# Windowed attention with sinks ahead of two expert layers: a stacked sink product, and queries and keys prepared for four heads at a time

**Profiler page.** One profiled execution on the slowest core, in us unless ns is written; L12 is line 12 of the kernel. 1 busy time (PEld: TensorE's weight loads), 2 busy tenths in 40 slices (PEclk: granted clock), 3 DMA queues, 4 the chain that ended last, 5 costly groups with the idle time before them and its releaser, 6 DMA issues. The chain is left out here.

```text
span 1093.8 us, 23696 instructions
## 1 busy us (share of the span) xinstructions
PE 1025.9 (94%) x5796; PEld 851.0 (78%) x5797; DVE 519.7 (48%) x1510; ACT 497.9 (46%) x1258; POOL 264.0 (24%) x359
## 2 busy tenths in 40 slices
PE   7999999999759999999999999948999999999996
PEld 5887888878647888888887888737888888888884
DVE  4877767777746363265353663464311133111132
ACT  4777767777515443355352552414322243222242
POOL 3343433333630111113111111111211112111121
PEclk8999989999869999999999999979999999999998
DMA  6334333345139151153233551016511115111110
GB/s 222 128 132 164 128 139 143 117 168 191 59 119 334 44 190 40 40 182 123 102 116 112 187 186 40 30 45 251 187 43 46 42 53 176 49 39 49 39 39 3
DMA packets 45123, 122.88 MB, mean 112 GB/s; under 512 B 6060, under 2 KB 6940, under 8 KB 42016
## 3 DMA queue, kind: packets, MB, share of 16 engines
q1 hardware_dynamic: 36064, 99.44, 26.4%
q0 software_dynamic: 8880, 22.43, 5.8%
q10 hardware_dynamic: 144, 0.60, 0.1%
HBM read 98.86 MB, written 25.46 MB: 114 GB/s over the span
## 5 line engine op out<-in xcount | busy, mean ns | idle before, releaser
L866 PE MATMUL h_ps<-slots,xhi 128*128 (+1 forms) x440 | 181.1, 412 | 5.3 <-DVE xlo L1018 4.9
L866 PE MATMUL y_ps<-slots,hThi 128*128 x440 | 181.3, 412 | 3.9 <-DVE hTlo L1074 3.9
L868 PE MATMUL y_ps<-slots,hTlo 128*128 x440 | 174.9, 397 | 0.0
L867 PE MATMUL y_ps<-slots,hThi 128*128 x440 | 174.6, 397 | 0.0
L867 PE MATMUL h_ps<-slots,xhi 128*128 (+1 forms) x440 | 173.7, 395 | 0.0
L868 PE MATMUL h_ps<-slots,xlo 128*128 (+1 forms) x440 | 173.3, 394 | 0.0
L1074 DVE TENSOR_TENSOR hTlo<-hT_ps,hThi 128x512 fp32r<-128x512 f32 x110 | 70.9, 686 | 179.7 <-ACT hThi L997 179.5
L1018 DVE TENSOR_TENSOR xlo<-x_ps,xhi 128x512 fp32r<-128x512 f32 x57 | 39.4, 691 | 240.0 <-ACT xhi L972 238.7
L966 ACT ACTIVATE hid<-h_ps 128x512 f32<-128x512 f32 x110 | 65.9, 599 | 192.1 <-PE h_ps L868 192.1
L992 ACT ACTIVATE yrow<-y_ps,paybuf 128x512 f32<-128x512 f32 x55 | 37.9, 689 | 218.2 <-PE y_ps L868 218.2
L339 PE MATMUL attn_out<-values,probsT 128*128 128x64 f32 x704 | 100.3, 287 | 8.6 <-DVE probsT L230 5.1
(11 more groups left out here) (173 smaller groups left out, 1721.0 us busy)
## 6 DMA issues: line engine op xcount, KB each, us to landing
staging<-in_w SPq DMA_DIRECT2D x48, 1024.0 KB, 6.7
raw<-in_qk SPq DMA_DIRECT2D x24, 1040.0 KB, 4.9
xin<-bucket SPq DMA_DIRECT2D x57, 256.0 KB, 2.7
values<-in_v SPq DMA_DIRECT2D x24, 256.0 KB, 5.0
bucket<-zeros POOLq DMA_DIRECT2D x10, 264.0 KB, 2.3
bucket<-zeros SPq DMA_DIRECT2D x6, 264.0 KB, 2.1
paybuf<-bucket POOLq DMA_DIRECT2D x55, 8.0 KB, 2.2
consts<-in_consts ACTq DMA_DIRECT2D x1, 584.0 KB, 7.0
```

The lines of the kernel that those rows point to most:

```text
L866: pe.matmul(out, lhs_hi[:, c, :], hi, start=(start and k == 0), stop=False, skip_group_check=True)
L867: pe.matmul(out, lhs_hi[:, c, :], lo, start=False, stop=False, skip_group_check=True)
L868: mm = pe.matmul(out, lhs_lo[:, c, :], hi, start=False, stop=(stop and k == len(chunks) - 1), skip_group_check=True)
```

**Starting point.**

| what | value |
|---|---|
| time, median of 3 runs | 1090.52 us (1090.51 to 1090.9) |
| the profiled execution: its time, its span | 1095.37 us, 1093.8 us |
| TensorE busy over the span | 1025.9 us, 94% |
| VectorE, ScalarE, GpSimd busy | 519.7, 497.9, 264.0 us |
| expert products L866, L867, 128x512 float32r | 412 and 395 ns each (their ends overlap the next) |
| VectorE subtraction of 128x1024 (L724) | 1255 ns |

**Task.**

```python
# attention: q, k, v of shape (4 batches, 8 heads, 768, 64), n_sink 4, window 128
scores = scale * np.matmul(q, k.transpose(0, 1, 3, 2))
is_sink = pos[None, :] < int(n_sink)
rel = pos[:, None] - pos[None, :]
keep = is_sink | ((rel >= 0) & (rel < int(window)))
scores = np.where(keep, scores, -1000000000.0)
a = np.exp(scores - np.max(scores, axis=-1, keepdims=True))
a = a / (np.sum(a, axis=-1, keepdims=True) + 1e-09)
out = np.matmul(a, v)
# then x = out as 3072 rows of 512, and two expert layers, each:
expert_idx = np.argmax(logits, axis=1)      # 8 experts; logits = x @ w_gate (+ bias in the second)
for e in range(E):
    out[mask] = gate_w[mask, None] * (np.maximum(x[mask] @ w1[e], 0.0) @ w2[e])
```

**Modification.** Three things. The sink product: the gathered sinks are stacked three times (96 rows); after the transposition they are rounded by ScalarE to float32r and VectorE turns the middle third into the remainder; the sink values stand as rounded, rounded and remainder, prepared once in step 2; one float32r product of 96 rows replaces the f32 product of 32. The sum plus epsilon and its reciprocal (`invert_sums`) stand in the step of the block's last exponentials plus one, instead of in `normalise` a step later. Rounding and splitting of queries and keys is done for four heads in every second step.

```diff
--- before.py
+++ after.py
@@ -30,6 +30,8 @@
 NBLK = S // P
 PAIRS = H // 2
 STEPS = NBLK * PAIRS
+QUAD = H // 2
+QSTEPS = STEPS // 2
 BAND = NSINK + P
 KEYS = P + NSINK + P
 SIDE = P + NSINK
@@ -119,15 +121,15 @@
     k_hi = sb("k_hi", [P, H, 2, BAND], F32R)
     k_lo = sb("k_lo", [P, H, 2, BAND], F32R)
     values = sb("values", [P, NBLK, D], F32)
-    vsink = sb("vsink", [H * NSINK, B, D], F32)
+    vsink = sb("vsink", [3 * H * NSINK, B, D], F32R)
     probs = sb("probs", [P, 2, H, KEYS], F32)
-    psink = sb("psink", [P, H, NSINK], F32)
+    psink = sb("psink", [P, 3, H, NSINK], F32)
     sums = sb("sums", [P, 2, H], F32)
     denom = sb("denom", [P, H], F32)
     rsum = sb("rsum", [P, H], F32)
     nmax = sb("nmax", [P, 2, 2], F32)
     probsT = sb("probsT", [P, 2, 2, 2, P], F32)
-    sinkT = sb("sinkT", [H * NSINK, P], F32)
+    sinkT = sb("sinkT", [3 * H * NSINK, P], F32R)
     xrow = sb("xrow", [P, 2, ROW], F32)
     xT = sb("xT", [P, DC, P], F32)
     masks = sb("masks", [P, 4, KEYS], BF16)
@@ -152,8 +154,10 @@
     t_ps = [ps(f"turned{i}", [P, 512], F32) for i in range(2)]
     o_ps = ps("attn_out", [P, D], F32)
     m_ps = ps("attn_misc", [P, 512], F32)
-    sink_ps, logit_ps, rank_ps, total_ps = (m_ps[0:H * NSINK, 0:P], m_ps[:, 128:136], m_ps[:, 136:144],
+    sink_ps, logit_ps, rank_ps, total_ps = (m_ps[0:3 * H * NSINK, 0:P], m_ps[:, 128:136], m_ps[:, 136:144],
                                             m_ps[:, 144:152])
+    low, mid, top = (slice(i * H * NSINK, (i + 1) * H * NSINK) for i in range(3))
+    vsink_raw = stream.staging[low, 0:2, :].rearrange("p a (b n) -> p (a b) n", b=2)
 
     raw_loaded = [sem("raw_loaded_even"), sem("raw_loaded_odd")]
     values_loaded = [sem(f"values_loaded{i}") for i in range(NBLK)]
@@ -170,6 +174,10 @@
     pT_act = sem("pT_act")
     pv_done = sem("pv_done")
     sink_turned = sem("sink_turned")
+    sink_hi = sem("sink_hi")
+    vsink_loaded = sem("vsink_loaded")
+    vsink_hi = sem("vsink_hi")
+    vsink_split = sem("vsink_split")
     sink_gathered = sem("sink_gathered")
     sink_ready = sem("sink_ready")
     out_ready = sem("out_ready")
@@ -213,10 +221,10 @@
 
         return i if (c == 1) == (i % 2 == 1 or i == 0) else i - 1
 
-    def parts(j):
+    def quad_parts(j):
 
         i, k, g = of(j)
-        heads = slice(2 * k, 2 * k + 2)
+        heads = slice(2 * k, 2 * k + QUAD)
         both = raw[:, g % 2, :]
         return ((both[:, 0:H * P].rearrange("p (h n) -> p h n", h=H)[:, heads, :], q_parts[:, g % 2, heads, :]),
                 (both[:, H * P:].rearrange("p (h n) -> p h n", h=H)[:, heads, :], k_hi[:, heads, g % 2, :]),
@@ -238,8 +246,8 @@
         def load(i, b):
             if has(b, 4 * (i - 2)):
 
-                sp.wait_ge(q_split, b * STEPS + 4 * (i - 1))
-                sp.wait_ge(k_split, b * STEPS + 4 * (i - 1))
+                sp.wait_ge(q_split, b * QSTEPS + 2 * (i - 1))
+                sp.wait_ge(k_split, b * QSTEPS + 2 * (i - 1))
             sp.dma_start(raw[:, i % 2, :], dram["qk"][bass.ds(b, 1), i].rearrange("a p n -> p (a n)"))\
               .then_inc(raw_loaded[i % 2], 16)
             if has(b, 4 * (i - NBLK)):
@@ -260,8 +268,8 @@
 
         sp.wait_ge(vsink_zero, 1)
         for h in range(H):
-            sp.dma_start(vsink[h * NSINK:(h + 1) * NSINK, :, h * DH:(h + 1) * DH],
-                         dram["vsink"][h * NSINK:(h + 1) * NSINK]).then_inc(small_loaded, 16)
+            sp.dma_start(vsink_raw[h * NSINK:(h + 1) * NSINK, :, h * DH:(h + 1) * DH],
+                         dram["vsink"][h * NSINK:(h + 1) * NSINK]).then_inc(vsink_loaded, 16)
         for i in range(2, NBLK):
             load(i, 0)
         with sp.Fori(1, B) as b:
@@ -278,8 +286,9 @@
     def _(pe):
         def scores(s, b):
             i, k, g = of(s)
-            pe.wait_ge(q_split, b * STEPS + (s + 1))
-            pe.wait_ge(k_split, b * STEPS + (s + 1))
+            if s % 2 == 0:
+                pe.wait_ge(q_split, b * QSTEPS + (s // 2 + 1))
+                pe.wait_ge(k_split, b * QSTEPS + (s // 2 + 1))
             if has(b, s - 2):
                 pe.wait_ge(probs_ready, b * STEPS + (s - 1))
             lo = P if i == 0 else 0
@@ -322,7 +331,8 @@
                 if has(b, 4 * g - 1):
                     pe.wait_ge(logits_out, b * NBLK + g)
                 pe.wait_ge(sink_gathered, b * NBLK + (g + 1))
-                pe.transpose(sink_ps, psink[:, :, :].rearrange("p h n -> p (h n)"), ident).then_inc(sink_turned, 1)
+                pe.transpose(sink_ps, psink[:, :, :, :].rearrange("p r h n -> p (r h n)"), ident)\
+                  .then_inc(sink_turned, 1)
 
         def weigh(j, b):
             i, k, g = of(j)
@@ -343,7 +353,7 @@
             mm.then_inc(pv_done, 1)
             if k == PAIRS - 1:
                 if isinstance(b, int) and b == 0:
-                    pe.wait_ge(small_loaded, 16 * (4 + H))
+                    pe.wait_ge(vsink_split, 1)
                 bb = b + g // NBLK
                 pe.matmul(o_ps[:, :], sinkT[:, :], vsink[:, bass.ds(bb, 1), :].rearrange("p a n -> p (a n)"),
                           start=False, stop=True, skip_group_check=True).then_inc(out_ready, 1)
@@ -406,12 +416,12 @@
         act.dma_start(dram["consts_sb"][:, 0:FIRST_CONST], dram["consts"][:, 0:FIRST_CONST])\
            .then_inc(dram["const_loaded"][0], 16)
 
-        def round_parts(j, b):
+        def round_quad(j, b):
             i, k, g = of(j)
             if k == 0:
                 act.wait_ge(raw_loaded[g % 2], b * (NBLK // 2 * 16) + (g // 2 + 1) * 16)
 
-            (q, q_hi), (keys, keys_hi), _ = parts(j)
+            (q, q_hi), (keys, keys_hi), _ = quad_parts(j)
             nc.scalar.activation(q_hi, q, ACT.Copy, scale=SCALE).then_inc(q_rounded, 1)
             nc.scalar.copy(keys_hi, keys).then_inc(k_rounded, 1)
 
@@ -438,15 +448,20 @@
                 act.wait_ge(sink_turned, b * NBLK + (g + 1))
                 if has(b, 4 * g - 1):
                     act.wait_ge(out_ready, b * NBLK + g)
-                nc.scalar.copy(sinkT[:, :], sink_ps).then_inc(sink_ready, 1)
+                nc.scalar.copy(sinkT[:, :], sink_ps).then_inc(sink_hi, 1)
 
         def step(s, b):
             if has(b, s - 1):
                 out_T(s - 1, b)
             if has(b, s):
                 exps(s, b)
-            if has(b, s + 4):
-                round_parts(s + 4, b)
+            if s % 2 == 1 and has(b, s + 3):
+                round_quad(s + 3, b)
+            if isinstance(b, int) and b == 0 and s == 2:
+                act.wait_ge(vsink_loaded, 16 * H)
+                for rows in (low, mid):
+                    last = nc.scalar.copy(vsink[rows, :, :], vsink_raw)
+                last.then_inc(vsink_hi, 1)
             if s % 4 == 2 and has(b, s - 3):
                 g = (s - 3) // 4
                 act.wait_ge(x_turned, b * NBLK + (g + 1))
@@ -469,8 +484,8 @@
             if piece is not None:
                 stream.split_hi(nc, act, 0, 0, piece)
 
-        for j in range(PAIRS):
-            round_parts(j, 0)
+        for j in range(0, PAIRS, 2):
+            round_quad(j, 0)
         walk(act, step)
 
     @block.vector
@@ -483,7 +498,7 @@
             dve.wait_ge(dram["const_loaded"][1], 16)
             nc.vector.tensor_copy(carry, cst("bucket0"))
             nc.vector.tensor_copy(before, cst("before")).then_inc(setup, 1)
-            dve.wait_ge(small_loaded, 16 * (4 + H))
+            dve.wait_ge(small_loaded, 16 * 4)
             nc.vector.tensor_copy(modalf[:, :], modal[:, :].rearrange("p (g w) -> p g w", w=2)[:, :, 0])\
               .then_inc(dve_own, 1)
             dve.wait_ge(dve_own, 1)
@@ -501,9 +516,9 @@
             dve.wait_ge(dve_own, 4)
 
         def split_q(j, b):
-            (q, q_hi), _, _ = parts(j)
+            (q, q_hi), _, _ = quad_parts(j)
             lower = slice(DH, P)
-            dve.wait_ge(q_rounded, b * STEPS + (j + 1))
+            dve.wait_ge(q_rounded, b * QSTEPS + (j // 2 + 1))
             nc.vector.scalar_tensor_tensor(out=q_hi[lower], in0=q[lower], scalar=SCALE, in1=q_hi[lower].bitcast(F32),
                                            op0=ALU.mult, op1=ALU.subtract).then_inc(q_split, 1)
 
@@ -521,12 +536,19 @@
                 if has(b, j - 2):
                     dve.wait_ge(pv_done, b * STEPS + (j - 1))
                 pair_copy(nc.vector.tensor_copy, j).then_inc(pT_dve, 1)
-
-        def normalise(g, b):
+            if j % 4 == PAIRS - 1:
+                g = j // 4
+                dve.wait_ge(sink_hi, b * NBLK + (g + 1))
+                nc.vector.tensor_tensor(sinkT[mid, :], sink_ps[mid], sinkT[mid, :].bitcast(F32), ALU.subtract)\
+                  .then_inc(sink_ready, 1)
+
+        def invert_sums(g, b):
             dve.wait_ge(probs_ready, b * STEPS + 4 * g + 4)
             nc.vector.tensor_scalar(denom[:, :], sums[:, g % 2, :], 1e-9, None, ALU.add).then_inc(norm_own, 1)
             dve.wait_ge(norm_own, b * 2 * NBLK + (2 * g + 1))
```

(26 more changed lines are left out.)

**Effect.** The edit cost 4.1% of the run time.

| kernel | time, median | all runs |
|---|---|---|
| before | 1090.51 us | 1089.1 to 1090.9 |
| changed | 1135.24 us | 1133.45 to 1136.82 |

The ratio is 1.0409, with a 95% interval from 1.039 to 1.0429: the kernel is 44.7 us slower, and the forecast range (1095 to 1119 us) does not hold it. The profiled execution of the changed kernel took 1134.03 us (span 1132.5), 38.7 us more than the profiled one of before. The expert layers are as they were: from the first expert product to the end 774.0 us, against 773.4 before. All of the difference lies in the attention.

A forecast was written before the change was run, and what follows sets the result against it. The prediction took TensorE to set the pace in the attention: 1090.5 us, less 19 for the sink product, plus 35 for the late gather, plus 5 at the start, about 1111, stated as 1108 us, range 1095 to 1119.

The forecast's parts named there:

- the mechanism of the forecast: On GpSimd the gather of the sinks stands behind the same step's key split, so TensorE waits: about +40 us.
- TensorE sets the pace, the other engines have slack: In the attention TensorE is busy 97.62 of 100 us, VectorE 74.23, ScalarE 68.10; only TensorE's gains and waits count.
- the 14 us that the forecast leaves as net gain: Without the late gather's loss: about -19 us from the sink product in 24 blocks, about +5 us at the start.
- The shorter sink product saves 0.8 us a block: On TensorE the sink product falls from about 1.05 us to about 0.25 us, in 24 blocks about -19 us.
- The gather comes about 2 us late: At a block's end TensorE's sink transposition starts late, mean 1.7 us, 24 times: about +40 us, perhaps 5 replacing old waits.
- The sink values cost 5 us at the start: Once, at step 2, ScalarE copies 32x2,048 twice, VectorE waits and subtracts: about +5 us.
- At the lower clock TensorE's own work hides most of it: Of the some 2 us delay of TensorE's sink transposition, most is hidden at lower clock; mean taken as 1.7 us.
- the forecast's sum: For the whole kernel: 1090.5 - 19 + 35 + 5, about 1111 us.
- Since waits seldom add up in full: TensorE's waits seldom add up in full, so the forecast was stated as 1108 us instead of about 1111.

**Why the prediction was wrong.**

**The main cause** of the 44.7 us (1090.51 to 1135.24 us, ratio 1.0409) is one place in GpSimd's list: the gather of the sinks stands behind the key split of the same step, and that waits for ScalarE's rounding of the same step. TensorE stands still for it 20 times in 24 blocks, 33.3 us instead of 1.9 us, and is granted half its clock (1.2 instead of 2.4 GHz) for 91 us of the attention instead of 27. With only these two operations exchanged in the changed kernel the time is 1092.56 us, ratio 0.9995, with waits of 2.0 us and 21 us at half clock. So their order alone is worth 43 to 45 us. That was the mechanism of the forecast, and its direction was right; its size was not (1111 us by its sum, 1108 us stated, 1095 to 1119 as the range).

- **TensorE sets the pace, the other engines have slack.** Right for the loss. For the gain it was too simple: with the stacked product alone the kernel took 1085.1 us, a gain of 0.7% and not of 18 us, since the products of the next pair then wait for VectorE's output row and sink factors, 21.8 us instead of 2.7. With the order put right in the whole change, too, the 14 us that the forecast leaves as net gain do not show: the kernel is level with the one before, with 16.1 us of these waits.
- **The shorter sink product saves 0.8 us a block.** Right: it holds TensorE 0.31 us instead of 1.06.
- **The gather comes about 2 us late, 1.7 us in the mean, some 40 us in all, of which 5 replace old waits.** Near: in a block compared in both traces the transposition starts 2.85 us after the last exponential instead of 1.09, the waits of 1.6 to 2.0 us make 33.3 us, and the old waits for VectorE's copies fell by 4.9 us.
- **The sink values cost 5 us at the start.** Right for the start itself: the first gather comes at 27.4 us instead of 22.1, and at 22.4 if the values are prepared batch by batch; of that 2.5 us show in the median.
- **"At the lower clock TensorE's own work hides most of it."** This is the step that failed. Half clock was taken as given, a stretch in which a wait is hidden. But the waits bring more of it: the changed kernel is granted 1.2 GHz for 91 us of the attention, the kernel before for 27, and its work takes longer meanwhile. The sum had no term for that. With TensorE kept occupied during the wait by twelve products that nobody reads, the changed kernel took 1113.29 us instead of 1135.24, near the forecast's sum of 1111, with 6 us at half clock instead of 91, though the gather was as late. That is 0.26 to 0.30 us for each us at half clock, and 0.29 us is also what 63 runs of the unchanged kernel give, whose times vary with the clock that they were granted. The blocks of the changed kernel give less, 0.21 us: its attention takes 304.3 us, and would take 285 if all blocks were as long as those at full clock. For the 64 us more at half clock in the attention that makes 13 to 19 us, and 23 us if the clock over the whole span is taken (159 against 80 us). Another estimate: TensorE's busy time between the first and the last gather grew from 259.0 to 268.6 us although the sink products' own fell from 25.8 to 14.3 us, which makes 21 us for the rest. By these estimates the term left out is 13 to 23 us, most of the 24 us by which the forecast's sum was too low. What makes the clock fall after one wait and not after the next of the same length stays open.
- **What the sum gives with measured terms.** Waits +31, old waits -5, product -18, start +5, clock +13 to +23: 26 to 36 us, against 38.7 us between the two profiled executions and 44.7 us between the medians. The rest is not assigned.
- **"Since waits seldom add up in full" the forecast was lowered from 1111 to 1108 us.** The runs showed the opposite: with nothing changed but a gather made late by repeated copies, 23.9 us of waits cost about 27 us, and 69.8 us of waits 128 us.

The same waits are dearer where the sink product is still plain f32: with only the rounding for four heads the kernel took 1168.99 us, 76 us over the kernel before, with 33.0 us of waits and, in an execution of 1188.23 us, 197 us at half clock; with TensorE kept occupied 1119.52 us. At half clock the plain product takes 2.00 us and the stacked one 0.57. In the whole change the stacked product thus takes back 30 to 34 us of what the longer pieces had cost. The reciprocals moved ahead do nothing (1091.51 us alone; without them the changed kernel takes 1135.26 us).

With the gather ahead of the key split, the sink values prepared batch by batch and TensorE's wait for the sink factors right ahead of the sink product, the change takes 1081.57 us, 0.8% less than the kernel before. It is then held by VectorE's row (13.1 us of waits) and its choice of experts (7.0 us).

**What to carry to other kernels.**

When pieces of work are made longer and less frequent, look at what stands behind them in the same engine's queue: a short operation that another engine waits for belongs ahead of a long one that has steps of slack. A late release that comes back in every block can cost more than its waits: here 31 us of new waits came with 64 us more at half clock, at 0.2 to 0.3 us for each. Compare the granted clock of the two kernels before explaining a difference, and keep TensorE occupied during the wait, with work that nobody reads, to separate the two; where runs of one kernel vary with the clock that they were granted, they give its price with nothing changed. A gain on the busiest engine is worth only the distance to the next one, and the waits for that one show it only once the gain is taken.

**What the runs showed of the hardware that was not expected.**

- The granted clock falls with TensorE busy most of the time. In the changed kernel TensorE is busy 229.94 of 260 us, no wait for the sinks is longer than 2.03 us, and the clock is 0.85; with twelve products of 256 columns in the wait it is 0.99. With the rounding for four heads alone, busy 237.57 of 260 us (an execution of 1188.23 us), it is 0.71. In the kernel before it falls to 0.50 soon after 152 us, with TensorE busy 5.99 of the 6 us from 146 to 152.
- A us at half clock cost 0.2 to 0.35 us here, less than the 0.5 us that it would if TensorE's work alone set the time: 0.29 us over 63 runs of the kernel before, 0.26 to 0.30 between the changed kernel and the one kept occupied, 0.21 by the blocks of the changed kernel. Where a plain f32 product of 512 columns stands in each block it is 0.34 us (49 us of time for 146 us less at half clock, by the clock of the timed runs over their whole span). That product takes 1.06 us at 2.4 GHz and 2.00 us at 1.2 GHz. The Trainium skill, FP8 and Floating Point Precision, section "TensorE Precision Notes", gives four passes for true f32. The trace agrees roughly: the f32 product takes 1.06 us and the stacked float32r product of as many columns 0.31 us, 3.4 times less.
- Gathering the sinks three times over costs GpSimd almost nothing: 0.26 us for 128x96 against 0.21 us for 128x32.
- ScalarE's and GpSimd's pieces of double length take less than double: GpSimd's key split 1.33 us against two of 0.77 on average, ScalarE's rounding 0.64 us against two of 0.42, VectorE's remainder 0.69 us against two of 0.42 at best. The time saved was on engines that did not set the pace.
